# Products, masks and 64-row matmuls of a pair of heads regrouped on TensorE; third step's masks and sums ahead of the third score unit

**Trace summary.** The page is one execution under the profiler, slowest core; times in us unless marked ns, Lnnn a source line. Parts: engine busy times, 40 slices in busy tenths (PEclk is TensorE's granted clock), DMA queues, the critical chain, the costliest instruction groups (busy, mean ns, idle before and its releaser), DMA issues.

```text
span 1096.2 us, 19204 instructions
## 1 busy us (share of the span) xinstructions
PE 1033.8 (94%) x6683; PEld 839.3 (77%) x6684; DVE 519.8 (47%) x933; ACT 363.2 (33%) x597; POOL 272.7 (25%) x163
## 2 busy tenths in 40 slices
PE   7999999999986998999899878999999999999998
PEld 3667667666675786887688756999989999899997
DVE  5564775874544527324722643343433434244332
ACT  3445344453314225113512532322323222232222
POOL 0444565564523307102600545010100101000000
PEclk9999999998999999999899977999999999999999
DMA  3222252341349517312711534010100101000000
GB/s 91 58 71 81 73 144 65 91 142 31 93 122 308 202 47 266 108 38 94 256 71 38 190 119 132 1 30 29 29 30 0 29 29 29 29 1 1 29 1 29
DMA packets 43080, 88.41 MB, mean 81 GB/s; under 512 B 13968, under 2 KB 13968, under 8 KB 43024
## 3 DMA queue, kind: packets, MB, share of 16 engines
q1 hardware_dynamic: 33216, 65.35, 18.9%
q10 hardware_dynamic: 6768, 12.32, 3.3%
q0 software_dynamic: 3040, 9.96, 3.1%
HBM read 67.68 MB, written 19.94 MB: 80 GB/s over the span
## 4 chain that ended last, share of the span: by engine, by line
PE 86%; DVE 4%; issue 3%; DMA 2%; ACTq 2%; ACT 2%; POOL 1%; SPq 1%; DVEq 0%; POOLq 0%
PE ps L937 19%; PE ps L950 18%; PE ps L889 11%; PE ps L866 10%; PE ps L561 5%; PE ps L645 2%; PE ps L656 2%; PE ps L519 2%; PE ps L632 2%; PE ps L725 2%; PE ps L569 2%; PE ps L531 1%; PE ps L875 1%; PE ps L511 1%; PE ps L522 1%
## 5 line engine op out<-in xcount | busy, mean ns | idle before, releaser
L937 PE MATMUL ps<-th,wparts 128*128 128x384 f32 x768 | 198.5, 339 | 4.5 <-ACT orow L1194 3.0
L950 PE MATMUL ps<-wparts,gh 128*128 128x512 f32 x576 | 179.4, 392 | 0.0
L937 PEld LDWEIGHTS ps<-th,wparts 128*128 128x128 f32 x768 | 142.3, 190 | 12.9 <-issue 3.9
L866 PE MATMUL ps<-wparts,xh 128*128 x368 | 121.3, 412 | 15.2 <-DVE xl L1474 12.2
L937 PE MATMUL ps<-tl,wparts 128*128 128x384 f32 x384 | 130.3, 339 | 0.0
L889 PE MATMUL ps<-wparts,hh 128*128 x352 | 113.2, 403 | 7.8 <-issue 4.4
L950 PEld LDWEIGHTS ps<-wparts,gh 128*128 128x128 f32 x576 | 106.6, 188 | 18.3
L1560 DVE TENSOR_SCALAR act_g<-act_g 128x384 f32<-128x384 f32 x96 | 34.5, 359 | 169.0 <-ACT act_g L1183 169.0
L950 PE MATMUL ps<-wparts,gl 128*128 128x512 f32 x288 | 113.7, 395 | 0.0
L437 POOL TENSOR_TENSOR wparts<-stage,wparts 128x1024 fp32r<-128x1024 f32 x32 | 87.9, 2763 | 102.1 <-ACT wparts L1000 100.3
L1183 ACT ACTIVATE act_g<-ps 128x384 f32<-128x384 f32 x96 | 47.2, 492 | 180.3 <-PE ps L937 179.7
(11 more groups left out here) (223 smaller groups left out, 1644.8 us busy)
## 6 DMA issues: line engine op xcount, KB each, us to landing
stage<-weights SPq DMA_DIRECT2D x52, 512.0 KB, 4.4
stage_first<-weights SPq DMA_DIRECT2D x28, 512.0 KB, 5.0
xs<-x_sorted ACTq DMA_DIRECT2D x24, 256.0 KB, 2.7
y_slots<-yrow ACTq DMA_DIRECT2D x23, 256.0 KB, 2.1
kraw<-kT SPq DMA_DIRECT2D x16, 288.0 KB, 2.9
qraw<-qT SPq DMA_DIRECT2D x16, 288.0 KB, 3.8
out<-orow SPq DMA_DIRECT2D x18, 256.0 KB, 2.1
vbuf<-v_main SPq DMA_DIRECT2D x16, 256.0 KB, 2.5
```

The source lines that it names most:

```text
L866: mm = nc.tensor.matmul(ps[:, half, :], x[:, c, :], wparts[:, at], start=c == 0 and x is xh and part == 0, stop=c == DC - 1 and x is xl)
L937: mm = nc.tensor.matmul(ps[:, H_B[f % 2], 0:GN], wparts[:, at:at + P], x[:, r, c, :], start=c == 0 and x is th and part == 0, stop=c == DC ...
L950: mm = nc.tensor.matmul(ps[:, j, :], x[:, f % RING, P * j:P * j + P], wparts[:, at:at + D], start=f == 0 and x is gh and part == 0, stop=f ...
```

**Starting point.**

- time, median of 3 runs: 1094.16 us (1091.07 to 1095.92)
- profiled execution, its own time: 1097.95 us
- its span: 1096.2 us
- PE / PEld busy, share of the span: 1033.8 us (94%) / 839.3 us (77%)
- DVE / ACT / POOL busy: 519.8 us (47%) / 363.2 us (33%) / 272.7 us (25%)
- PE / DVE busy within 60 to 100 us, both of 40 us: 39.86 us / 26.49 us, granted clock 1.00
- PE / DVE busy within 100 to 140 us: 38.33 us / 23.61 us, granted clock 1.00
- PE waited for VectorE's last row maximum before the memory product (L632 on L1270), 20 to 300 us: 3.8 us, 4 times
- exponentials of the units (L1027): 48, the first at 20.3 us, the last at 293.5 us

**Reference program.**

```python
scores = scale * np.matmul(q, k.transpose(0, 1, 3, 2))      # B, H, S, D = 4, 8, 576, 64
scores = np.where(causal, -1000000000.0, scores)
scores = scores - scores.max(-1, keepdims=True)
a = np.exp(scores)
a /= a.sum(-1, keepdims=True) + 1e-09
local = np.matmul(a, v)
mem_out = np.einsum('bhsd,bhde->bhse', q_p, M_prev) / mem_norm
attn_out = g * mem_out + (1 - g) * local                    # -> x, 2304 x 512
# experts: E = 8, D = 512, F = 1024; each row goes to its argmax expert
out[mask] = gate_w[mask, None] * (np.maximum(xe @ w1[e], 0.0) @ w2[e])
# dense: 512 -> 2048 -> 512
h = x @ w_in
g = np.where(h > 0.0, h, alpha * (np.exp(np.minimum(h, 0.0)) - 1.0))
y = g @ w_out
```

**Change tried.** The score units are cut in two functions, `unit_products` (all products over 64 rows of a unit) and `unit_masks` (causal mask and maxima; those that work on 64 rows come first). Row scores are cut in the same way in `row_products` and `row_masks`. In an ordinary pair the 64-row products of a unit of scores and of a step of the maxima now stand together, and so do the 128-row masks of both. Step 0 of the maxima moves from behind `weigh_front` to right behind the products of unit 0, and step 1 from behind `weigh_rest` to behind the products of unit 1. The value tail and the tail's share of the sums, both over 64 rows, stand together behind `weigh_rest`. The tail's exponential comes ahead of unit 0's on ScalarE. Which start and stop flags the matmuls carry changes with the order; the matmuls themselves, their shapes and their number stay.

```diff
@@ -233,6 +233,9 @@
         RANKS_B = (B_MAX + 1, B_MAX + 1, B_MAX + 1, B_REST)
         COPIES = (BANK - FREE - QT * E + E) // E
 
+        ROW_TILES = ((0, 2), (1,), (3,))
+        BLOCKS = (((0, 0, MAIN, 0),), ((0, MAIN, S, 0), (1, P, S, TAIL)), ((2, 2 * P, S, 0), (3, 3 * P, S, S - 2 * P)))
+
         A_B, TURN_B, Y_B = 4, (5, 6), 2
         H_B, T_B = (3, 6), (4, 5, 7)
 
@@ -289,7 +292,7 @@
 
                 pair, r = b * PB + m, m % 2
                 if free:
-                    sp.wait_ge(u_done, (pair - 2) * UNITS + 2)
+                    sp.wait_ge(u_done, (pair - 2) * UNITS + 1)
                     sp.wait_ge(q_lo, pair - 1)
                     sp.wait_ge(k_lo, pair - 1)
                     sp.wait_ge(q_phi, pair - 1)
@@ -504,24 +507,27 @@
 
         @block.tensor
         def _(pe):
-            def mask_rows(out, at):
-                nc.tensor.matmul(out, identb[at, at], negtri[at, at], start=False, stop=True)
-
             def mask_keys(out, at, stop):
                 return nc.tensor.matmul(out, negtri[at, at], identb[at, at], start=False, stop=stop)
 
-            def row_scores(b, m, tiles):
+            def row_products(b, m, tiles):
 
                 r, at = m % 2, 0
                 for i in tiles:
                     keys = P * (i + 1)
                     for h in range(2):
                         nc.tensor.matmul(ps[:, B_MAX + h, at:at + keys], qhi[half(h), r, P * i:P * i + P],
-                                         khi[half(h), r, 0:keys], start=True, stop=False)
+                                         khi[half(h), r, 0:keys], start=at == 0, stop=False)
+                    at += keys
+
+            def row_masks(tiles):
+
+                at = 0
+                for i in tiles:
                     for h in range(2):
-                        mm = nc.tensor.matmul(ps[:, B_MAX + h, at + P * i:at + keys], identb[:], negtri[:],
-                                              start=False, stop=True)
-                    at += keys
+                        mm = nc.tensor.matmul(ps[:, B_MAX + h, at + P * i:at + P * i + P], identb[:], negtri[:],
+                                              start=False, stop=i == tiles[-1])
+                    at += P * (i + 1)
                 mm.then_inc(s_done, 1)
 
             def row_scores_tail(b, m):
@@ -549,57 +555,56 @@
                 else:
                     pe.wait_ge(max_done, pair * STEPS + step)
                 if step < STEPS - 1:
-                    row_scores(b, m, ((0, 2), (1,), (3,))[step])
+                    row_products(b, m, ROW_TILES[step])
                 else:
                     row_scores_tail(b, m)
 
-            def block(out, m, j, first, last, stop=True):
-
-                r, keys = m % 2, slice(P * j, P * j + P)
-                for n, (k, q) in enumerate(((khi, qhi), (klo, qhi), (khi, qlo))):
-                    for h in range(2):
-                        nc.tensor.matmul(out(h)[:, 0:last - first], k[half(h), r, keys], q[half(h), r, first:last],
-                                         start=n == 0, stop=False)
-                if first == P * j:
-                    for h in range(2):
-                        mask_keys(out(h)[:, 0:P], slice(0, P), False)
-                for i in range(first // P, min(last, MAIN) // P):
-                    for h in range(2):
-                        at = P * i - first
-                        mm = nc.tensor.matmul(out(h)[:, at:at + P], negmax[:, r, i, h:h + 1].to_broadcast([P, P]),
-                                              identb[:], start=False, stop=P * i + P == last)
-                if last == S:
-                    at = MAIN - first
-                    for h in range(2):
-                        mm = nc.tensor.matmul(out(h)[:, at:at + TAIL],
-                                              negmax[half(h), r, QT - 1, 0:1].to_broadcast([HD, P]),
-                                              identb[half(h), half(h)], start=False, stop=True)
-                return mm
-
-            def unit(b, m, u, prev):
-
-                pair = b * PB + m
-                banks = unit_banks(m, u)
-
-                def columns(lo, hi):
-                    return lambda h: banks[:, h, lo:hi]
-
+            def maxima_masks(step):
+
+                row_masks(ROW_TILES[step])
+
+            def unit_products(b, m, u, prev):
+
+                pair, r = b * PB + m, m % 2
                 if u == 0:
                     pe.wait_ge(k_lo, pair + 1)
                     pe.wait_ge(q_lo, pair + 1)
-                    pe.wait_ge(max_done, pair * STEPS + STEPS)
                     if m or prev:
                         pe.wait_ge(p_done, pair * UNITS - 1)
-                    mm = block(columns(0, BANK), m, 0, 0, MAIN)
                 elif u == 1:
                     if m or prev:
                         pe.wait_ge(p_done, pair * UNITS)
-                    block(columns(0, TAIL), m, 0, MAIN, S)
-                    mm = block(columns(TAIL, BANK), m, 1, P, S)
                 else:
-                    pe.wait_ge(p_done, pair * UNITS + 1)
-                    block(columns(0, S - 2 * P), m, 2, 2 * P, S)
-                    mm = block(columns(S - 2 * P, BANK), m, 3, 3 * P, S)
+                    pe.wait_ge(p_done, pair * UNITS + 2)
+                banks = unit_banks(m, u)
+                for j, first, last, at in BLOCKS[u]:
+                    keys = slice(P * j, P * j + P)
+                    for n, (k, q) in enumerate(((khi, qhi), (klo, qhi), (khi, qlo))):
+                        for h in range(2):
+                            nc.tensor.matmul(banks[:, h, at:at + last - first], k[half(h), r, keys],
+                                             q[half(h), r, first:last], start=n == 0 and at == 0, stop=False)
+
+            def unit_masks(b, m, u):
+
+                pair, r = b * PB + m, m % 2
+                banks = unit_banks(m, u)
+                pe.wait_ge(max_done, pair * STEPS + STEPS)
+                for j, first, last, at in BLOCKS[u]:
+                    if last == S:
+                        for h in range(2):
+                            mm = nc.tensor.matmul(banks[:, h, at + MAIN - first:at + S - first],
+                                                  negmax[half(h), r, QT - 1, 0:1].to_broadcast([HD, P]),
+                                                  identb[half(h), half(h)], start=False, stop=False)
+                for j, first, last, at in BLOCKS[u]:
+                    if first == P * j:
+                        for h in range(2):
+                            mask_keys(banks[:, h, at:at + P], slice(0, P), False)
+                    for i in range(first // P, min(last, MAIN) // P):
+                        for h in range(2):
+                            mm = nc.tensor.matmul(banks[:, h, at + P * i - first:at + P * i - first + P],
+                                                  negmax[:, r, i, h:h + 1].to_broadcast([P, P]),
+                                                  identb[:], start=False,
+                                                  stop=P * i + P == MAIN and (j, first, last, at) == BLOCKS[u][-1])
                 mm.then_inc(u_done, 1)
 
             def unit_tail(b, m, prev):
@@ -650,19 +655,25 @@
 
                 pair, r = b * PB + m, m % 2
                 if more_units:
-                    pe.wait_ge(p_done, (pair + 1) * UNITS + 2)
+                    pe.wait_ge(p_done, (pair + 1) * UNITS + 1)
                 for j in range(QT - 1):
                     for h in range(2):
                         nc.tensor.matmul(ps[half(h), B_REST, 0:S - FRONT], vbuf[:, r, h, j, :],
                                          attended(r, h, j, FRONT, S), start=j == 0, stop=False)
+            def tail_of_values(b, m):
+
+                r = m % 2
                 for h in range(2):
                     nc.tensor.matmul(ps[half(h), B_REST, MAIN - FRONT:S - FRONT], vtail[half(h), r, :],
                                      tailT[half(h), r, :], start=False, stop=True)
+                pe.wait_ge(front_copied, b * PB + m + 1)
+                for h in range(2):
+                    nc.tensor.matmul(ps[GROUP * h:GROUP * h + GROUP, B_FRONT, 2 * P:2 * P + TAIL],
+                                     onesf[half(h), :], tailT[half(h), r, :], start=True, stop=False)
 
             def weigh_sums(b, m, more_units):
 
                 pair, r = b * PB + m, m % 2
-                pe.wait_ge(front_copied, pair + 1)
                 if more_units:
                     pe.wait_ge(keys_added, (pair + 1) * 3)
                 key_tiles = 1 if more_units else QT - 1
@@ -674,15 +685,12 @@
                             of_keys = probT[:, r, :, KEYS_AT[j] + P * (i - j):KEYS_AT[j] + P * (i - j) + P]
                         nc.tensor.matmul(ps[GROUP * i:GROUP * i + GROUP, B_FRONT, 0:2 * P]
                                          .rearrange("p (h q) -> p h q", h=2), onesf[:], of_keys,
```

(63 more changed lines are left out.)

**After the run.** Change in run time: +1.1%.

| | before | after |
|---|---|---|
| time, median | 1094.55 us (1091.07 to 1095.92, 4 runs) | 1105.78 us (1105.14 to 1110.26, 4 runs) |
| ratio | | 1.0108, 95% interval 1.008 to 1.0136 |
| span of the profiled execution | 1096.2 us | 1103.4 us |
| first and last exponential of a unit | 20.3 and 293.5 us | 22.1 and 305.0 us |

The account below looks back on a forecast made before the run. TensorE was taken to set the attention's pace. Ordinary pairs 12 x 0.55 = 6.6, routing 3 x 1.1 = 3.3, last pair about 1, old waits about 3, less about 2 for new waits: 12 us off, 1082 us, range 1074 to 1090.

Parts of the forecast that it names:

- The step that failed: Step 0 of the maxima, behind unit 0's products: TensorE waits 0.9 to 1.0 us for VectorE's readout, in 12 pairs.
- an excursion: TensorE going from 128-row work to 64-row work and back in the attention: costs up to 0.28 us, taken as 0.22.
- a forecast of 1.5 us: Ordinary pair, 12 stretches of 64-row work before and 5 after: 7 x 0.22 = 1.5 us saved, before the new wait.
- old waits that did not go: TensorE's wait for the last maximum before the memory product, 3.8 us in all, was to go; old waits counted about 3.
- The prediction's strongest case against itself: Masks delay the signal to VectorE; TensorE waits for row maxima and readout over 2 us per ordinary pair: about 1100 us.

**Why the prediction was wrong.**

It gave 1082 us, faster by about 12 us; measured were 1105.78 us against 1094.55, slower by 11 us.

**The main cause.** The new order makes TensorE wait in front of step 0 of the next pair's maxima until VectorE has read the memory product out of the same banks. These waits come to 18.8 us in 11 places, and behind the long ones TensorE's clock falls, an estimated 11 us more; together they outweigh what the grouping gains. The prediction foresaw 0.9 to 1.0 us a pair. Six of the waits are of that length, the five others are 2.4 to 2.6 us. Moving only the third unit's masks back ahead of the last step of the maxima cuts the waits to 10.9 us and takes the ratio to the kernel before from 1.0108 to 1.0003.

**The step that failed** was "VectorE reads the memory product out of the same banks until 136.84 [...] TensorE will stand 0.9 to 1.0 us there". It took the readout's time from the old trace as fixed. But the change also puts the third unit's masks behind the last step of the maxima. So ScalarE's exponential of that unit comes later, and GpSimd's sum over the keys, which it releases, starts 0.12 us ahead of a VectorE product of two SBUF operands with ten elements a partition. In the old kernel it started 1.4 us ahead. The product lasts until the sum ends: 2.01 us in place of 0.71 us, and 0.17 us with nothing beside it. The readout queues behind it. The proof is the kernel with the change in which this one product is folded into the operations that read PSUM and everything else stays: no wait for the readout is longer than 1.14 us, close to the forecast, and the ratio is 0.9996.

**What was left out altogether** is the clock, the largest of the errors. Behind a gap of 2.61 us the granted clock was 0.64 over 4.7 us, at its low level for most of it; eight masks took 1.06 us in place of 0.61 us. With the gaps filled by matmuls that have no other use the mean clock from 20 to 300 us was 0.99 in place of 0.95, and about 26 us of added work in place of 18.1 us of waiting left the time about where it was. From this the slower clock cost an estimated 11 us. The old trace did show the effect, once: its clock was 1.00 in every 40 us from 20 to 260 us, but behind two waits of 0.56 and 0.94 us it fell to 0.50 from 266 to 270 us. The prediction gave it no term.

**What was right: the grouping saves time.** The prediction priced an excursion, a stretch of 64-row products between 128-row work, at 0.22 us. With products and masks grouped inside each unit and step and all else left in place, the kernel took 1087.17 us, ratio 0.9925. An ordinary pair fell from 15.9 to 15.4 us for three excursions fewer, 0.18 us each. A fourth excursion fewer gave 0.11 us. For the whole new order, the pair of 17.1 us in the kernel with the gaps filled, less 2.3 us of filling and 0.2 us of wait, gives 14.6 us: 1.3 us less than before for seven excursions fewer, 0.19 us each, against a forecast of 1.5 us. The gain was nearly right; the sum set too little against it.

**The rest of the account.** Against the change stand 18.8 us of readout waits and an estimated 11 us of clock, 30 us together; the time grew by 11 us, so about 19 us were gained, near the 1.3 us in each of 11 or 12 ordinary pairs and something in the others. The forecast had set about 23 us of gains against 11 us of waits. So of the 23 us between the forecast and the measurement, about 7 are the longer waits, 11 the clock and 4 a smaller gain, all by estimate. To that smaller gain belong old waits that did not go: TensorE still waits 3.0 us for the last maximum before the memory product, 3.8 us before. The prediction's strongest case against itself named waits of over 2 us in each pair and 1100 us. It had the right kind of cause and the wrong origin: later masks did delay the readout, but by way of ScalarE and GpSimd, not through VectorE's maxima.

**The early order is not worth keeping as it is.** With step 0 alone put early into the old kernel, it became 0.46% slower. With step 0 alone put back in the changed kernel, this stayed 0.63% slower than the old one, since VectorE's maxima now held up the early step 1, twice for 3.8 to 3.9 us. With the readout first on VectorE and the small product folded, ordinary pairs came to 15.0 us, yet the time only to 1.0001 of the old kernel. Of the orders tried, those that leave the steps of the maxima where VectorE has its answers ready were the fastest.

**What to carry to other kernels.**

Group matmuls that use the same rows of the array, but only as far as the order of what other engines wait for stays; here the grouping inside a unit gained 0.75%, the full new order lost 1.1%. When a move delays a signal, follow it to the engine that it releases and ask what that will now run beside: one 128x10 operation of two SBUF operands, held behind a GpSimd operation in five of the turns that mattered, cost 12 us over the kernel. A wait of over 2 us on a busy TensorE is to be counted twice, as the five here show: by its length, and by the work behind it at 1.2 GHz. Waits of 0.4 us in each pair left the clock full in the execution that was profiled.

**What the runs showed of the hardware.**

- VectorE's TENSOR_TENSOR with both operands in SBUF stood until GpSimd's TENSOR_TENSOR had ended (128x10: 2.01 us in place of 0.17; in the kernel before 0.71 us, the rest of the sum's time). Five of 128x8 took 4.36 us beside two GpSimd operations. One with an operand in PSUM was not held (128x256 in 0.42 us beside the sum).
- In the changed kernel the mean granted clock over the 4.7 us behind the five waits of 2.4 to 2.6 us was 0.70, 0.64, 0.50, 0.64 and 0.50. Behind the six waits of 0.9 to 1.1 us it was 1.00 five times, and 0.50 once, at 203.4 us, with another wait of 1.0 us just before. Waits of 0.4 us in each pair, in the old kernel with step 0 early, left it at 1.00 from 20 to 300 us. The same kernel differs in this from one execution to the next: with the small product folded, 1087.62 us at a mean clock of 0.984 and 1103.28 us at 0.969.
- A change from 128-row to 64-row work and back cost 0.18 to 0.19 us in the sum over a pair; one more such change taken out of the kernel with the grouping alone saved 0.11 us. The Trainium skill, "TensorEngine Tiling (Array Packing)", section "Key Properties", says that changing the tiling mode drains TensorE; the shorter pair agrees with that, though no run shows the drain by itself.
